# A soft-MoE kernel: a rotated loop body on TensorE, a reordered attention drain, and two weight units moved to earlier steps

### What is the reference?

```python
# attention, chunks of 64, head_dim 64, 8 x 8 heads, 576 positions
scores = scale * q_c @ k_c.T;  attn = softmax(scores, axis=-1);  x = attn @ v_c     # x: [4608, 512]
# soft MoE, 8 experts x 4 slots, hidden 1024
logits = x @ phi                                  # [4608, 32]
d = softmax(logits, axis=0);  slot_input = d.T @ x
for e in range(8):
    slot_out[e] = relu(slot_input[e] @ w1[e]) @ w2[e]     # 4 MB of float32 weights each
x = softmax(logits, axis=1) @ slot_out
# dense layer
h = maximum(maximum(x @ w1, x @ w2), x @ w3)      # 512 -> 768
out = h @ w_out
```

### What was edited?

On TensorE, `turn_x` and `sum_logits` move from the end of a loop step to the start of the next one, so that the loop ends without them and the drain can put them where it will. `lT_in_sb` starts at 1 by a new memset, and the waits on it count one more. In the drain, the values of quantum 16 come before the turn of x of quantum 15; the values of quantum 17 go to pair_t, free once its turned probabilities are copied, not to pair_x. VectorE normalises quantum 16 ahead of the row sums of 17, and ScalarE copies the turned probabilities of 17 ahead of the turned x of 15. SyncE issues one expert unit each at steps 4 and 5, and one at the last step where there were three; the total of 16 stays.

```diff
--- before.py
+++ after.py
@@ -329,7 +329,7 @@
             load_v(1)
 
 
-            units = {0: 1, 1: 1, QUANTA - 1: 3}
+            units = {0: 1, 1: 1, 4: 1, 5: 1, QUANTA - 1: 1}
             for i in range(QUANTA):
                 if i + 2 < QUANTA:
                     load_qk(i + 2)
@@ -446,7 +446,7 @@
 
             def sum_logits(i, lt=logitT, to=ps_l):
 
-                pe.wait_ge(lT_in_sb, i + 1)
+                pe.wait_ge(lT_in_sb, i + 2)
                 for t in range(2):
                     mm = pe.matmul(to[:, t, :], lt[:, P * t:P * t + P], sel[:, 0, :], start=True, stop=True)
                 mm.then_inc(l_done, 1)
@@ -475,6 +475,12 @@
 
                 for k in range(2):
                     i = 2 * g + k
+                    if exists(i - 3):
+                        with late() if late and k == 0 else nullcontext():
+                            turn_x(i - 3, (2 * par + k - 3) % 4)
+                    if exists(i - 4):
+                        with late() if late else nullcontext():
+                            sum_logits(i - 4)
                     if exists(i):
                         scores(i, k, g)
                     if exists(i - 2):
@@ -487,11 +493,6 @@
                     if k == 1 and has_group(g - 2) and not (isinstance(g, int) and g - 2 == GROUPS - 1):
                         with late() if late else nullcontext():
                             dispatch(g - 2, par)
-                    if exists(i - 2):
-                        turn_x(i - 2, (2 * par + k - 2) % 4)
-                    if exists(i - 3):
-                        with late() if late and k == 0 else nullcontext():
-                            sum_logits(i - 3)
 
             body(0, 0)
 
@@ -504,12 +505,15 @@
 
 
             n = QUANTA - 1
+            sum_logits(n - 3)
             values(n - 1, 0, GROUPS - 1, 0, (shifted, QUANTA))
             turn_probs(n, 1)
+            turn_x(n - 2, 3)
+            values(n, 1, GROUPS - 1, 2, (pT_sb, QUANTA))
             part_logits(n - 2)
-            values(n, 1, GROUPS - 1, 4, (xT_in_sb, n))
             turn_x(n - 1, 0, pair_s)
             sum_logits(n - 2)
+            pe.wait_ge(xT_in_sb, n)
             turn_x(n, 1)
             part_logits(n - 1)
             part_logits(n, xT_last, ps_lT_last)
@@ -517,7 +521,7 @@
             sum_logits(n, logitT_last, ps_l_last)
             dispatch(GROUPS - 2, 1)
 
-            pe.wait_ge(lT_in_sb, QUANTA)
+            pe.wait_ge(lT_in_sb, QUANTA + 1)
             pe.wait_ge(h1T_zero, 1)
             for j in range(4):
                 pe.matmul(ps_acc2[32 * j:32 * j + 32, :], h1T[0][:, 0, :], x_tile(0), start=True, stop=False,
@@ -730,6 +734,7 @@
 
             dve.memset(factor[:, :], 0.0).then_inc(xT_in_sb, 1)
             dve.memset(dsum[:, :], 0.0).then_inc(l_in_sb, 1)
+            dve.memset(rowsum[:, :], 0.0).then_inc(lT_in_sb, 1)
             dve.memset(acc[:, :], 0.0).then_inc(acc_done, 1)
             dve.memset(h1T[0][:, :, :], 0.0).then_inc(h1T_zero, 1)
             dve.memset(runmax[:, :], -3.0e38).then_inc(started, 1)
@@ -844,14 +849,14 @@
             greatest_scores(n, 1)
             shift(n, 1)
             normalise(n - 2, 1, 3, g - 1)
+            keep_logits(n - 3)
             sums(n - 1, 0)
             invert(n - 1, 0)
+            normalise(n - 1, 0, 0, g, pair_s)
             sums(n, 1)
             invert(n, 1)
-            keep_logits(n - 3)
+            normalise(n, 1, 1, g, pair_t)
             group_sum(g - 2)
-            normalise(n - 1, 0, 0, g, pair_s)
-            normalise(n, 1, 1, g)
             keep_logits(n - 2)
             group_max(g - 1)
             group_add(g - 2)
@@ -1080,8 +1085,8 @@
             copy_probT(n - 1)
             copy_logitT(n - 3)
             exps(n, 1)
+            copy_probT(n)
             copy_xT(n - 2)
-            copy_probT(n)
             copy_logitT(n - 2)
             copy_xT(n - 1, pair_s)
             copy_xT(n, pair_x, xT_last)
```

### Where does the old version spend its time?

One profiled execution on the slowest core, in us unless ns is written; L12 is line 12 of the kernel. 1 busy time (PEld: TensorE's weight loads), 2 busy tenths in 40 slices (PEclk: granted clock), 3 DMA queues, 4 the chain that ended last, 5 costly groups with the idle time before them and its releaser, 6 DMA issues.

```text
span 370.0 us, 10371 instructions
## 1 busy us (share of the span) xinstructions
PE 347.2 (94%) x4301; PEld 197.5 (53%) x4301; DVE 224.4 (61%) x406; ACT 166.5 (45%) x260; POOL 71.1 (19%) x80
## 2 busy tenths in 40 slices
PE   6688999999998889979989999999999999999997
PEld 3667879787976634333324444444444444444444
DVE  2687999999999567961777445344444444444400
ACT  1335555555555402063275464555454454445421
POOL 3000000000000010000016344333333333333310
PEclk9899999999999999998999999999999999999999
DMA  7997599999999999999400111111111111111122
GB/s 281 380 377 274 208 371 395 415 417 412 414 415 380 425 397 424 415 419 411 170 0 3 57 57 59 58 58 57 57 52 41 50 57 57 57 57 54 39 78 85
DMA packets 20777, 78.00 MB, mean 211 GB/s; under 512 B 2704, under 2 KB 2960, under 8 KB 16656
## 3 DMA queue, kind: packets, MB, share of 16 engines
q1 hardware_dynamic: 20752, 77.67, 53.2%
HBM read 68.22 MB, written 9.44 MB: 210 GB/s over the span
## 4 chain that ended last, share of the span: by engine, by line
PE 64%; DVE 18%; DMA 8%; issue 6%; ACT 2%; SPq 1%; DVEq 0%; ACTq 0%
PE bank L672 33%; DMA ring<-experts 5%; DVE arena L770 4%; DVE rowmax L764 4%; DVE rowsum L743 3%; DMA arena<-kT 3%; PE pair_t L655 3%; PE pair_x L655 3%; PE pair_s L655 3%; PE pair_s L400 2%; PE pair_x L425 2%; PE pair_x L599 2%; PE bank L684 2%; PE pair_x L434 2%; DVE acc L814 1%
## 5 line engine op out<-in xcount | busy, mean ns | idle before, releaser
L672 PE MATMUL bank<-ring 128*128 128x512 f16 x594 | 135.9, 379 | 0.6 <-ACT ring L1157 0.6
L672 PEld LDWEIGHTS bank<-ring 128*128 128x128 f16 x594 | 57.9, 98 | 71.1 <-ACT ring L1157 1.1
L1237 POOL TENSOR_TENSOR ring<-ring 128x512 f16<-128x512 f32 x54 | 62.5, 1158 | 106.2 <-ACT ring L1150 106.2
L1150 ACT CAST ring<-ring 128x512 f16<-128x512 f32 x54 | 33.2, 617 | 55.9 <-DVE ring L1009 55.9
L1001 DVE SCALAR_TENSOR_TENSOR ring<-pair_x,ring 128x512 f32<-128x512 f32 x26 | 18.0, 691 | 40.7 <-ACT ring L1144 40.6
L1001 DVE SCALAR_TENSOR_TENSOR ring<-pair_s,ring 128x512 f32<-128x512 f32 x27 | 18.7, 692 | 38.9 <-ACT ring L1144 38.8
L400 PE MATMUL pair_s<-arena 64*64 64x64 f32 x1152 | 28.7, 226 | 6.9 <-DVE arena L770 2.8
L400 PEld LDWEIGHTS pair_s<-arena 64*64 64x64 f32 x1152 | 26.2, 135 | 8.8 <-issue 8.3
L764 DVE TENSOR_REDUCE rowmax<-pair_s 128x16 f32<-128x1024 f32 x18 | 21.9, 1219 | 12.2 <-PE pair_s L400 12.2
L425 PE MATMUL pair_x<-arena 64*64 64x64 f32 x1088 | 26.8, 224 | 1.8 <-issue 1.1
L1157 ACT ACTIVATE ring<-bank,unscale 128x512 f32<-128x512 f32 x35 | 23.8, 683 | 9.9 <-PE bank L672 9.4
(11 more groups left out here) (157 smaller groups left out, 442.5 us busy)
## 6 DMA issues: line engine op xcount, KB each, us to landing
ring<-experts SPq DMA_DIRECT2D x29, 1024.0 KB, 10.4
arena<-qT SPq DMA_DIRECT2D x18, 512.0 KB, 5.7
arena<-kT SPq DMA_DIRECT2D x18, 512.0 KB, 7.5
arena<-v SPq DMA_DIRECT2D x18, 512.0 KB, 7.7
out<-ring SPq DMA_DIRECT2D x35, 256.0 KB, 2.0
arena<-w SPq DMA_DIRECT2D x12, 384.0 KB, 16.4
arena<-experts SPq DMA_DIRECT2D x3, 1024.0 KB, 12.8
work<-wout SPq DMA_DIRECT2D x1, 1536.0 KB, 10.6
```

The costliest lines, as they stand in the source:

```text
L672: mm = pe.matmul(bank[6 + m % 2][:, :], left, right, start=(r == 0), stop=(r == 3 * FB - 1))
L1150: act.copy(h_hi[par][:, f, :], h32[f % 2]).then_inc(hi_done, 1)
L1237: pool.tensor_tensor(h_lo[par][:, f, :], h32[f % 2], h_hi[par][:, f, :], ALU.subtract)\
```

### How fast was the old version?

| what | before |
|---|---|
| median of 3 runs | 372.67 us (371.02 to 374.09) |
| the profiled execution's own time | 371.82 us |
| its span in the trace | 370.0 us |
| PE busy | 347.2 us (94%) |
| DVE busy | 224.4 us (61%) |
| ACT busy | 166.5 us (45%) |
| bytes moved by DMA | 78.00 MB |
| expert units: issue to landing, median of 29 | 10.4 us |
| steady attention steps (50 to 112 us) | 12.4 us for two |
| first expert matmul starts | 134.95 us |
| last part before the dense layer's weights (L636) starts | 179.2 us |

### What happened to the run time?

The edit saved 0.55% of the run time.

The changed kernel takes 370.36 us (median of 20 runs, 367.43 to 376.0); the kernel before, on the same chips, takes 371.81 us (median of 20, 369.67 to 374.09). The ratio is 0.9945, 95% interval 0.9925 to 0.9965, that is 2.0 us less (1.3 to 2.8 us). The direction was forecast; of the 5.5 us forecast some 2 came, and the median lies at the upper end of the range of 364.8 to 370.8 us.

What follows compares the result with a forecast made beforehand. It took a full DMA queue and VectorE to bound the steady steps, DMA and TensorE the experts. Drain 2.0, wait 2.45 and clock 1.4 us made 5.8, taken as 5.5 off 372.67: 367.2 us, range 364.8 to 370.8.

Steps and rivals of the forecast that it cites:

- 2.45 us for a wait for weights in front of the last expert: Expert stage on TensorE: its one wait, for the last expert's first unit, was counted as a gain of 2.45 us.
- the 5.0 us: DMA queue: two 1 MB units moved to steps 4 and 5 take 5.0 us of transfers, at 415 GB/s, off the full stretch.
- the moved units fit in steps 4 and 5: Steady steps 4 and 5: the queue uses only 0.52 and 0.64 of its share, so two 1 MB units fit.
- the queue is full at 400 to 425 GB/s from about 50 to 175 us: DMA queue from about 50 to 175 us: full at 400 to 425 GB/s, while VectorE paces the steady steps.
- the experts start 2.0 us earlier by the new order of the drain: Drain: values of quanta 16 and 17 begin near 116.2 and 120.0 us, so the experts start 2.0 us earlier.
- the turned loop costs 0 us: TensorE's loop: same order cut elsewhere, extra branches standing where it waits for VectorE, so 0 us.
- The last expert's first unit should land near 161 us where it was 165.9, unless the queue runs empty in the drain; it has about 0.5 us to spare there: Last expert's weights: landing near 161 us instead of 165.9, with about 0.5 us to spare before the queue empties in the drain.
- the terms add up: Whole kernel: 2.0 us drain, 2.45 us wait and about 1.4 us lower clock make 5.8 us, taken as 5.5 us.
- 1.4 us of lower clock behind the wait go with the wait: Last expert's matmuls behind the wait: about 1.4 us saved, 0.87 us in the first group and about 0.6 us in another.

### Why was the prediction right in its direction and wrong in its size?

The prediction was 5.5 us off 372.67 us: 2.0 us for the drain, 2.45 us for a wait for weights in front of the last expert, and 1.4 us for matmuls that ran at the lower clock behind that wait, capped by 5.0 us that two 1 MB units, moved to earlier steps, would take off the DMA queue. The measured gain is 2.0 us (ratio 0.9945, interval 0.9925 to 0.9965). The term that failed is the 5.0 us: the last expert's first weights came 1.6 us earlier, counted from the first steady step of the attention (0.8 us from the start of the program), and nothing of the wait was saved.

**The main cause of the small gain: the DMA queue ran thin between 128 and 146 us, with too little issued to keep its throughput, as the transfers that follow the moved units can't be issued before the drain and the first expert release their places.** There the throughput fell from 407 to 347 GB/s, and the last expert still waited 2.69 us for its weights. With the same change, the same bytes, and four transfers no longer held back by expert 0's reads and issued earlier (expert 0 then computes from the weights of expert 1), the throughput stayed at 406 GB/s, the wait was gone, and the kernel took 0.9881 of the time before (0.9849 to 0.9913), 4.4 us less. That it isn't the substitution in expert 0 that gains is shown by the kernel before with the same substitution and four transfers released from expert 0's reads: 1.0006 (0.9969 to 1.0043).

Point by point:

- *That the moved units fit in steps 4 and 5, with the queue half used:* right. The throughput from 37 to 41 us rose from 182 to 335 GB/s, that from 44 to 48 us from 235 to 384, and the steady steps kept their 12.4 us for two. That the queue is full at 400 to 425 GB/s from about 50 to 175 us was read a little too evenly: in the page of the kernel before, the slices from 111 to 120 us and from 129.5 to 139 us have 380 and 397 GB/s.
- *That the experts start 2.0 us earlier by the new order of the drain:* right, and for the reason given. Counted from the first steady step (its row maximum on VectorE) it is 81.69 us where it was 83.56, 1.87 us. The values of quanta 16 and 17, forecast to begin near 116.2 and 120.0 us, began at 117.08 and 120.97 us, with all steps 0.82 us later than before. This later start hides a part of the gain in the profiled pair, and it scatters in all kernels (50.68 to 53.68 us in the profiles of both kernels and six variants). The profiles don't show that the change causes it: with the loop as before the first steady step started at 50.77 to 53.68 us, with the turned one at 50.68 to 53.59 us.
- *That the turned loop costs 0 us:* right for the steady steps, whose first and last row maxima are 62.07 us apart before and after. For the steps before them the scatter of 3 us leaves open whether there is a small cost.
- *"The last expert's first unit should land near 161 us where it was 165.9, unless the queue runs empty in the drain; it has about 0.5 us to spare there":* this is the step that failed. It landed at 165.2 us, 0.8 us earlier, or 1.6 us counted from the first steady step. The prediction turned 2 MB at 415 GB/s into 5.0 us, as if the queue were a line of bytes that is always full, and named as the only exception that it might run empty in the drain. With both changes it didn't run empty where the last values release a place (397 GB/s from 122 to 128 us); with the units moved alone it nearly did (271 GB/s, at a DMA share of 0.70). What the prediction left out are the next releases: the output weights, issued at 129.3 us (130.4 before), and the next four expert units, held until expert 0 has read the weights in their places (the first at 135.0 us, 136.1 before). These came only 1.0 us earlier, while the queue in front of them had lost 2.1 MB, 5.0 us by the prediction's own reckoning. The order of issue counts too: with the four units released early, but still issued behind the output weights, 128 to 134 us stayed at 330 GB/s and a wait of 0.85 us was left. Bytes taken from a full queue gained time here only as far as what stands behind them could move up.
- *That the terms add up:* with the releases as they are, the drain and the moved units are not two gains but one in two halves. With the units moved alone the kernel took 0.9985 of the time before (0.9944 to 1.0026), and the last expert came 0.1 us earlier; with loop and drain alone it took 1.0023 (0.9985 to 1.006), as the experts started 1.84 us earlier and waited 4.6 us for weights. Together they brought the last expert 1.6 us forward. The units make room in the queue, and the drain lets it be used.
- *That 1.4 us of lower clock behind the wait go with the wait:* in the profiled pair 1.4 us came (13.23 us from the last expert's first matmul to the first of the dense layer before, 11.82 us after), but not for the reason given. The wait stayed, and the clock didn't fall. Of six profiles with a wait in that place two have the clock fall (the kernel before, and the one with the units moved alone), four don't, one of them with the loop, drain and units of the kernel before and a wait of 2.46 us. So the 1.4 us are luck of this pair of profiles and can't be credited to the change; how often the timed runs have them isn't known.

The profiled spans add up: +0.82 us for the start of the steady steps, -1.58 us from there to the last expert and -1.41 us for the clock make -2.17 us, of -2.2 us. For the change itself 1.6 us is what the traces show, and it lies within the interval of the timed runs (2.0 us, 1.3 to 2.8).

In words of the Trainium skill, page HBM Reference, section Specifications (TRN2): a core that streams alone gets about 425 GB/s, bounded by its 16 DMA engines. This case's trace agrees with the figure, with 407 GB/s from 128 to 146 us in the kernel before and 411 GB/s from 52 to 110 us; that the engines are the bound no run here shows.

### What carries over to other kernels?

Before crediting earlier transfers with their bytes over the bandwidth, walk the queue behind them: for each later transfer write down when its place is released, and when the queue would be empty without the moved bytes. As this case suggests, the gain is bounded by the smallest lead of the queue over these releases, not by the bytes; no other case was tried. Units sent earlier behind an unchanged drain, and a faster drain behind a full queue, each brought no gain clear of the noise alone, and 2.0 us together, so time such changes together too.

### What did the runs show of the hardware that was not expected?

The DMA share, the busy share of the core's 16 DMA engines, doesn't tell whether a queue is full. From 128 to 134 us it read 1.01 at 406 GB/s before and 1.00 at 319 GB/s after the change. It fell a little from 140 to 146 us after the change, to 0.94 at 363 GB/s, and clearly with the units moved alone, to 0.70 at 271 GB/s (122 to 128 us). In a stretch where a queue may be running thin it is the throughput that has to be read. The Trainium skill, page Perfetto Trace Analysis, section Identifying the Most-Contended Engine, says the same: for DMA one should go by HBM utilisation, since with 16 engines occupancy misleads. The trace agrees, by the figures above. Why the engines read busy at 319 GB/s no run here shows.

TensorE's clock fell around one short wait and not around another. In the kernel before TensorE idled 2.45 us in front of the last expert, and its clock was at the lower level (1.2 GHz, shown as 0.50) just behind. Windows of the kernel before (us, busy time of PE, PEld, DVE, ACT and POOL, granted clock, DMA share, GB/s):

```profile
164.00:166.00 2.00, 0.07 (x4) 0.07 (x8) 0.12 (x1) 0.25 (x1) 0.00 (x0) 0.86 1.01 422
166.00:168.00 2.00, 2.00 (x20) 0.92 (x24) 0.00 (x0) 0.00 (x0) 0.00 (x0) 0.50 1.01 418
```

In the changed kernel it idled 2.69 us in the same place and kept 2.4 GHz (granted clock 1.00 from 164 to 168 us). A variant with the loop, drain and units of the kernel before, whose expert 0 computes from the weights of expert 1, idled 2.46 us there and kept it too. So a cost of 1.4 us was there in one profile and absent in another; what decides it no run here shows.
